# Moving two small operations off VectorE, a second row buffer, and an earlier expert load, in a fused attention and mixture-of-experts kernel

## The chip, the cores and the metric

The program runs on one core of a Trainium2 chip. A core has TensorE (PE in the profile), VectorE (DVE), ScalarE (ACT), GpSimd (POOL) and SyncE (SP), each with a program of its own, held together by semaphores. The metric is the time on the device of one execution in microseconds (us), lower is better.

## The reference, cut to what matters

A recurrent attention layer feeds a dense layer, which feeds a layer of eight experts of which each token uses one:

```
B, H, S, D = 4, 8, 768, 48
for t in range(S):
    cur = einsum('bhd,bhe->bhde', u * k[t], v[t])
    y[t] = einsum('bhd,bhde->bhe', r[t], state + cur)
    state = w[t] * state + einsum('bhd,bhe->bhde', k[t], v[t])
x = y as 3072 tokens of 384
h = x @ w_in                                  # 384 -> 2048
x = (max(h, 0) + alpha * min(h, 0)) @ w_out   # 2048 -> 384
logits = x @ w_gate                           # 8 experts
e = argmax(logits);  gate = softmax(logits)[e]
out = gate * (max(x @ w1[e], 0) @ w2[e])      # 384 -> 1024 -> 384
```

All is float32. The kernel gets that accuracy from float16 products by splitting each factor into a high and a low half and adding three products (high by high, high by low, low by high).

## The kernel before, in words

**Attention by chunks.** The 768 tokens of a batch element are worked in two halves of three chunks of 128. The decays are multiplied up along a chunk (`decays`, `inverses` on VectorE), keys and queries are scaled with them on GpSimd (`decayed_k`, `decayed_q`) and ScalarE (`decayed_keys`), and a chunk then takes three steps on TensorE: `scores`, `turn_k` (keys transposed) and `attend`, which adds to the running state (`state_add`) and makes the chunk's rows of y. `turn_x` transposes those rows for the dense layer. Between them VectorE masks the scores, makes the low halves (`att_low`, `low_k`, `low_x`), adds the state (`state`, after `decayed_state` has multiplied the old state `st` by the chunk's decay into `st_dec`) and finishes the rows (`y_rows`, which writes `ytok`). The values v arrive by DMA in `v_sb`; `v_high` (ScalarE) makes their high half `vh`, `v_low` (VectorE) the low half `vl`, both times 2^8. `row_products`, `row_weights` (GpSimd) and `row_sums` (VectorE, writes `c_sb`) make the term with u, and `diagonal` (GpSimd) multiplies it by v into `cv`.

**The dense layer in passes.** There are eight passes g of 16 steps f, one pass for each half of a batch element. At step f TensorE runs `hidden` for step f + 3 and `outputs` for step f; between the two a tile goes through ScalarE (`hidden_neg`, writes `neg`), VectorE (writes `gf`), ScalarE (`hidden_high`, `gh`) and GpSimd (`hidden_low`, `gl`). The attention of the next half lies between these steps: chunk c has its scores at f = 4c, its turned keys at 4c + 1, its attend at 4c + 2 and its turned rows at 4c + 3. TensorE, like every engine, takes its program in the written order, so whatever is late there holds all that follows.

**The gate.** At f = 2 of the next pass `rows_out` (ScalarE) copies a pass's three row tiles from PSUM to `xrow`; VectorE finds expert and place of each token, and GpSimd scatters the rows to DRAM at f = 12, 13 and 15 (`scatter`, queue of its own). `rows_out` waits until the scatters before it have landed, since there is one `xrow`. The first matmuls of `outputs` at f = 0 wait for `rows_out`, which empties their PSUM tiles.

**Expert weights.** From the end of pass 0 on, the 24 MB of expert weights also pass through the core: SP loads a piece into one of two stages (`load_hu`), ScalarE scales it and makes its high half (`unit_high`, lines 855 and 857), GpSimd its low half (`unit_low`, line 607), SP stores both to DRAM (`store_hu`). SP's program is one list, written out in `middle`: loads of the attention's inputs and pieces of expert weights stand in one order, and a load that waits holds all behind it. In `middle`, `load_tok(b, half, 1)` waits for `row_sums` of f = 10, and two stores and loads of expert pieces stand behind it.

**Experts.** After pass 7 the rows are read back, sorted by expert, and worked in tiles of 128 (`first`, `second`).

Of the kernel before, what the change touches and what calls it, by code (L numbers as in the profile page):

```python
# [24 lines left out]
ALU = mybir.AluOpType  # L25
# [7 lines left out]
DM = H * D  # L33
# [43 lines left out]
def build(nc, w, rk_in, rk_tok, v, u, w_in, alpha, w_out, w_out_t, w_gate, w_exp, out):  # L77
    ctx = ExitStack()
    with ctx:
# [57 lines left out]
        xrow = sb("xrow", [128, NC, ROWW], F32)  # L137
# [51 lines left out]
        t_a = sb("t_a", [128, REST, NE], F32)  # L189
        t_b = sb("t_b", [128, REST, NE], F32)  # L190
        t_row = sb("t_row", [128, REST], F32)
        t_last = sb("t_last", [128, REST], F32)
        t_exp = sb("t_exp", [128, REST], F32)
        t_x = sb("t_x", [128, REST], F32)
# [36 lines left out]
        late_cols = xrow[:, :, :].rearrange("p s n -> p (s n)")[:, 1024:1024 + 8 * NE]  # L231
        gcol = xrow[:, :, :].rearrange("p s n -> p (s n)")
# [23 lines left out]
        vl_done = sem("vl_done")  # L256
        wide_in = [sem(f"wide_in{i}") for i in range(5)]
# [93 lines left out]
        def _(sp):  # L351
# [107 lines left out]
            def middle(g, j):  # L459
# [64 lines left out]
        def _(pool):  # L524
# [52 lines left out]
            def row_weights(b, half, c):  # L577

                m, at = 6 * b + 3 * half + c, (half + c) % 2
                pool.wait_ge(rk_done, m + 1)  # L580
                pool.tensor_tensor(tok[:, at, 1, :], tok[:, at, 0, :], u_rep[:, :], ALU.mult).then_inc(ku_done, 1)

            def diagonal(b, half, c):
# [3 lines left out]
                pool.wait_ge(v_in[c], 16 * (2 * b + half + 1))  # L587
                if not (isinstance(m, int) and m < NC):
# [3 lines left out]
                                   ).then_inc(cv_done, 1)  # L592

            def scatter(g, j):

                if j == 0:
# [4 lines left out]
                                        in_=xrow[:, j, :], in_offset=None).then_inc(scattered, 16)  # L601
# [19 lines left out]
            row_weights(0, 0, 0)  # L621
            decayed_k(0, 0, 2)
            decayed_q(0, 0, 2)
            diagonal(0, 0, 0)
            for c in range(1, NC):
                row_products(0, 0, c)
                row_weights(0, 0, c)
                diagonal(0, 0, c)
# [3 lines left out]
            def body(b, first, last):  # L632
                for half in range(2):
# [4 lines left out]
                    for f in range(NF):  # L638
# [23 lines left out]
                        if not end:  # L662
                            if f in (3, 7, 11):
# [55 lines left out]
        def _(act):  # L719
# [34 lines left out]

            def turned_x(b, half, c, tile):
# [1214 lines left out]
```

## Time and profile before

| | us |
|---|---|
| median of 3 runs | 772.44 (772.15 to 773.25) |
| profiled execution | 773.2 |
| its span, first to last instruction | 771.5 |
| PE busy | 731.8 (95%) |
| DVE busy | 470.6 (61%) |
| POOL busy | 393.3 (51%) |
| ACT busy | 365.3 (47%) |

The passes of the dense layer fill the span from about 47 to 528 us; what lies ahead is the first half's attention and the weights' preparation, what lies behind is the experts. Busy is the time in which an engine works on an instruction. PE is busy nearly throughout, so the idle time of PE is what can be won without taking work from it; the other engines have idle time of their own that costs nothing by itself.

### The profile page before, as it was taken

What the parts mean: (1) busy time and instruction counts of PE and PEld (TensorE: products, weight loads), DVE (VectorE), ACT (ScalarE), POOL (GpSimd) and SP (SyncE); (2) the same over time, 40 slices, a digit from 0 to 9 for tenths busy, and PEclk for the clock granted to TensorE, in tenths of its full rate; (3) what the DMA queues carried; (4) which work ended last, traced back from release to release, by engine and by line L of the source; (5) the groups of instructions that cost most, each with busy time, mean ns of one, the idle gap of its engine ahead of it and who ended that gap; (6) DMA issues with size and microseconds to landing.
All of it is one profiled execution on the core that took longest, in us unless ns stands there. A gap on an engine that the chain in (4) does not pass through costs nothing.

```text
span 771.5 us, 17776 instructions
## 1 busy us (share of the span) xinstructions
PE 731.8 (95%) x6779; PEld 514.2 (67%) x6779; DVE 470.6 (61%) x970; ACT 365.3 (47%) x735; POOL 393.3 (51%) x379
## 2 busy tenths in 40 slices
PE   5899999999998999999999999998999999999996
PEld 3476655656655666665666666556788878878874
DVE  8898858778667777777787764645333323323321
ACT  3654566666656656647757665553122212212210
POOL 7454497778768759768777876252101111111111
PEclk9989999999999999999999999999999999999998
DMA  9928455465374663654644247994699776776773
GB/s 342 393 90 231 166 190 194 138 229 187 102 257 188 212 218 121 235 179 161 221 141 173 84 163 243 342 358 156 227 391 401 281 256 209 242 264 210 241 259 120
DMA packets 42695, 170.05 MB, mean 220 GB/s; under 512 B 5198, under 2 KB 13136, under 8 KB 37104
## 3 DMA queue, kind: packets, MB, share of 16 engines
q1 hardware_dynamic: 30160, 108.18, 39.5%
q10 hardware_dynamic: 8928, 50.51, 18.5%
q0 software_dynamic: 3520, 10.17, 3.4%
q8 instruction: 58, 0.95, 0.5%
q14 instruction: 29, 0.24, 0.1%
HBM read 132.30 MB, written 37.33 MB: 220 GB/s over the span
## 4 chain that ended last, share of the span: by engine, by line
PE 63%; POOL 9%; DMA 8%; DVE 6%; issue 6%; ACT 3%; SPq 1%; POOLq 0%; ACTq 0%; DVEq 0%
PE bank L1752 5%; PE bank L1754 5%; PE bank L1753 5%; PE bank L1743 5%; PE bank L1740 5%; PE bank L1741 5%; PE bank L1895 5%; PE bank L1897 5%; PE bank L1896 5%; PE bank L1861 4%; PE bank L1862 4%; PE bank L1863 4%; DMA arena<-w_exp_dram 3%; POOL act_buf L613 3%; DMA route_rows<-xrow,pos 2%
## 5 line engine op out<-in xcount | busy, mean ns | idle before, releaser
L613 POOL TENSOR_TENSOR act_buf<-act_buf 128x384 f16<-128x384 f32 x128 | 120.4, 940 | 138.9 <-ACT act_buf L809 137.8
L1306 DVE SCALAR_TENSOR_TENSOR act_buf<-neg,slope,bank 128x384 f32<-128x384 f32 x128 | 77.7, 607 | 91.6 <-ACT neg L802 90.9
L699 POOL DMA_INDIRECT out_dram<-neg,dest x28 | 27.6, 985 | 202.0 <-DVE neg L1569 202.0
L1752 PE MATMUL bank<-arena,act_buf 128*128 128x392 f16 x384 | 127.1, 331 | 2.4 <-ACT xrow L765 2.2
L1754 PE MATMUL bank<-arena,act_buf 128*128 128x392 f16 x384 | 126.9, 331 | 0.0
L1753 PE MATMUL bank<-arena,act_buf 128*128 128x392 f16 x384 | 126.9, 330 | 0.0
L1740 PE MATMUL bank<-xh,arena 128*128 128x384 f16 x384 | 125.1, 326 | 1.4 <-DVE arena L1038 0.8
L1741 PE MATMUL bank<-xl,arena 128*128 128x384 f16 x384 | 124.9, 326 | 0.0
L1861 PE MATMUL bank<-shared,arena 128*128 128x128 f16 x672 | 114.1, 219 | 2.2 <-DVE shared L1495 1.7
L1862 PE MATMUL bank<-shared,arena 128*128 128x128 f16 x672 | 114.1, 219 | 0.0
L1863 PE MATMUL bank<-shared,arena 128*128 128x128 f16 x672 | 114.1, 219 | 0.0
L802 ACT ACTIVATE neg<-bank 128x384 f32<-128x384 f32 x128 | 62.6, 489 | 105.2 <-PE bank L1743 104.9
L607 POOL TENSOR_TENSOR arena<-arena 128x768 f16<-128x768 f32 x52 | 89.0, 1712 | 0.0
L1743 PE MATMUL bank<-xh,arena 128*128 128x384 f16 x384 | 83.3, 326 | 0.0
L1495 DVE SCALAR_TENSOR_TENSOR shared<-bank,shared 128x512 f16<-128x512 f32 x56 | 38.7, 691 | 70.4 <-ACT shared L965 70.4
L965 ACT ACTIVATE shared<-bank 128x512 f16<-128x512 f32 x56 | 33.4, 597 | 86.0 <-PE bank L1863 86.0
L1895 PE MATMUL bank<-arena,shared 128*128 (+1 forms) x224 | 73.0, 326 | 1.1 <-issue 1.1
L1897 PE MATMUL bank<-arena,shared 128*128 (+1 forms) x224 | 73.0, 326 | 0.0
L1896 PE MATMUL bank<-arena,shared 128*128 (+1 forms) x224 | 73.0, 326 | 0.0
L1861 PEld LDWEIGHTS bank<-shared,arena 128*128 128x128 f16 x672 | 65.7, 98 | 2.7 <-DVE shared L1495 1.9
L809 ACT ACTIVATE act_buf<-act_buf 128x384 f16<-128x384 f32 x128 | 66.1, 516 | 2.2 <-DVE act_buf L1306 2.2
L1862 PEld LDWEIGHTS bank<-shared,arena 128*128 128x128 f16 x672 | 65.8, 98 | 0.4
(187 smaller groups left out, 1555.3 us busy)
## 6 DMA issues: line engine op xcount, KB each, us to landing
arena<-expert_split ACTq DMA_DIRECT2D x28, 1536.0 KB, 7.7
arena<-w_exp_dram SPq DMA_DIRECT2D x32, 768.0 KB, 6.3
expert_split<-arena SPq DMA_DIRECT2D x32, 768.0 KB, 4.4
arena<-expert_split SPq DMA_DIRECT2D x9, 1536.0 KB, 9.3
arena<-rk_in_dram SPq DMA_DIRECT2D x24, 512.0 KB, 6.4
arena<-rk_tok_dram SPq DMA_DIRECT2D x24, 384.0 KB, 3.7
arena<-w_dram SPq DMA_DIRECT2D x24, 256.0 KB, 6.4
shared<-route_rows ACTq DMA_DIRECT2D x31, 197.0 KB, 2.5
```

The lines of the kernel that those rows point to most:

```text
L613: pool.tensor_tensor(gl[:, f % 4, :], gf[:, f % 4, :], gh[:, f % 4, :], ALU.subtract).then_inc(gl_done, 1)
L1740: pe.matmul(at, wih[:, k, fs], xh[:, half, k, :], start=(k == 0), stop=False)
L1741: pe.matmul(at, wih[:, k, fs], xl[:, half, k, :], start=False, stop=False)
L1743: done = pe.matmul(at, wil[:, k, fs], xh[:, half, k, :], start=False, stop=(k == KD - 1))
L1752: pe.matmul(at, gh[:, f % 4, ts], woh[:, f, :], start=(f == 0), stop=False)
L1753: pe.matmul(at, gh[:, f % 4, ts], wol[:, f, :], start=False, stop=False)
L1754: last = pe.matmul(at, gl[:, f % 4, ts], woh[:, f, :], start=False, stop=(f == NF - 1))
L1861: pe.matmul(at, wh, x2h[:, n % 2, ks], start=(k == 0), stop=False)
L1862: pe.matmul(at, wh, x2l[:, n % 2, ks], start=False, stop=False)
L1863: last = pe.matmul(at, wl, x2h[:, n % 2, ks], start=False, stop=(k == KD - 1))
L1895: pe.matmul(at, hth[:, n % 2, fs], wh, start=(f == 0), stop=False)
L1896: pe.matmul(at, htl[:, n % 2, fs], wh, start=False, stop=False)
```

## The change

Five edits. `v_low` goes from VectorE to GpSimd; since GpSimd subtracts two tiles only, ScalarE first multiplies `v_sb` by 2^8 in place (a second instruction in `v_high`), and u is divided by 2^8 once at the start, so that `diagonal` may read the scaled v. `decayed_state` goes from VectorE, one instruction, to ScalarE, four instructions, and to other steps: f = 2 for chunk 0, and f = 6 and 10 behind `turned_x`. `xrow` gets two copies, so that `rows_out` waits for the scatters of two passes before. In `middle`, the third load of an expert piece stands ahead of `load_tok(b, half, 1)`. The tables of the last routing step move into `att_h` and `att_l`, which are free by then, to make room for the second `xrow`.

```
-        xrow = sb("xrow", [128, NC, ROWW], F32)
+        xrow = sb("xrow", [128, 2, NC, ROWW], F32)
...
@@ sync, middle
                 if b < B:
-                    load_tok(b, half, 1)
                     load_v(b, half, 1)
                 store_hu(j + 1)
                 load_hu(j + 3)
+                if b < B:
+                    load_tok(b, half, 1)
                 store_hu(j + 2)
                 load_hu(j + 4)
...
@@ gpsimd
+            def v_low(b, half, c):
+                pool.wait_ge(vh_done, 6 * b + 3 * half + c + 1)
+                pool.tensor_tensor(vl[:, c, :], v_sb[:, c, :], vh[:, c, :], ALU.subtract).then_inc(vl_done, 1)
...
                         if not end:
+                            if f in (1, 6, 8):
+                                v_low(nb, nh, (1, 6, 8).index(f))
...
@@ scalar, v_high
                 act.wait_ge(v_in[c], 16 * (2 * b + half + 1))
+                act.activation(v_sb[:, c, :], v_sb[:, c, :], ACT.Copy, scale=VS).then_inc(v_scaled, 1)
                 if not (isinstance(m, int) and m < NC):
                     act.wait_ge(y_ready, UP + m - 2)
-                act.activation(vh[:, c, :], v_sb[:, c, :], ACT.Copy, scale=VS).then_inc(vh_done, 1)
+                act.wait_ge(v_scaled, m + 1)
+                act.activation(vh[:, c, :], v_sb[:, c, :], ACT.Copy).then_inc(vh_done, 1)
...
+            def decayed_state(b, half, c):
+                act.wait_ge(pend_done, 6 * b + 3 * half + c + 1)
+                act.wait_ge(st_done, 5 * b + NC * half + c)
+                for p in range(NP):
+                    last = act.activation(st_dec[:, p, :], st[:, p, :], ACT.Copy, scale=pend[:, c, p:p + 1])
+                last.then_inc(dec_done, 1)
...
@@ scalar, rows_out
-                act.wait_ge(scattered, UPD + 16 * NC * g)
+                if g > 1:
+                    act.wait_ge(scattered, UPD + 16 * NC * (g - 1))
...
@@ scalar, body
+                            if f == 2 and nh == 1:
+                                decayed_state(nb, nh, 0)
                             if f % 4 == 2 and f > 3:
                                 turned_x(nb, nh, c, b_y)
+                                if c + 1 < NC and update(nh, c + 1):
+                                    decayed_state(nb, nh, c + 1)
...
@@ vector, mlp
-                        if f == 2:
-                            v_low(nb, nh, 0)
...
-                            if update(nh, c) and nh + c > 0:
-                                decayed_state(nb, nh, c)
                             y_rows(nb, nh, c, b_y)
```

Ahead of the passes the same two operations move: VectorE loses three low parts and two decayed states, ScalarE gets the two states (behind `turned_x` of chunks 0 and 1), GpSimd the three low parts.

SP's order in `middle`: the piece of before, in which `w_exp_dram` is a load of an expert piece, `expert_split` a store, `rk_tok_dram` the token products and `v_dram` the values.

```order
L403 DMA expert_split<-arena 128x2x1536
L392 DMA arena<-w_exp_dram 128x1536
L376 DMA arena<-rk_tok_dram 128x768
L387 DMA arena<-v_dram 128x384
L403 DMA expert_split<-arena 128x2x1536
L392 DMA arena<-w_exp_dram 128x1536
L403 DMA expert_split<-arena 128x2x1536
L392 DMA arena<-w_exp_dram 128x1536
```

Both the values and a store and a load of expert pieces stand behind the token products here. The same piece after the change:

```order
L404 DMA expert_split<-arena 128x2x1536
L393 DMA arena<-w_exp_dram 128x1536
L388 DMA arena<-v_dram 128x384
L404 DMA expert_split<-arena 128x2x1536
L393 DMA arena<-w_exp_dram 128x1536
L377 DMA arena<-rk_tok_dram 128x768
L404 DMA expert_split<-arena 128x2x1536
L393 DMA arena<-w_exp_dram 128x1536
```

The second store and the third load in the piece stand ahead of the token products; the values follow the store before them.

VectorE at f = 4 and 5 of pass 2, before (L1074 is `v_low`, L1147 `decayed_state`, L1172 `y_rows`):

```order
L1139 SCALAR_TENSOR_TENSOR ktok_l<-bank,ktok_h 128x512
L1074 SCALAR_TENSOR_TENSOR arena<-arena 128x384
L1185 MAX top<-xrow 128x8 x3
L1190 TENSOR_TENSOR ex<-xrow,top 128x24
L1193 MAX_INDEX topi<-top,xrow 128x8 x3
L1306 SCALAR_TENSOR_TENSOR act_buf<-neg,slope,bank 128x384
L1147 TENSOR_TENSOR st_dec<-st,pend 128x384
L1172 SCALAR_TENSOR_TENSOR ytok<-bank,cv 128x384
L1163 SCALAR_TENSOR_TENSOR st<-bank,st_dec 64x4x48 x2
L1118 TENSOR_REDUCE c_sb<-arena 128x8
```

The low part of v stands ahead of the step's `gf` (L1306), the decayed state ahead of `y_rows`. VectorE there after the change:

```order
L1168 SCALAR_TENSOR_TENSOR ktok_l<-bank,ktok_h 128x512
L1205 MAX top<-xrow 128x8 x3
L1210 TENSOR_TENSOR ex<-xrow,top 128x24
L1213 MAX_INDEX topi<-top,xrow 128x8 x3
L1326 SCALAR_TENSOR_TENSOR act_buf<-neg,slope,bank 128x384
L1192 SCALAR_TENSOR_TENSOR ytok<-bank,cv 128x384
L1183 SCALAR_TENSOR_TENSOR st<-bank,st_dec 64x4x48 x2
L1147 TENSOR_REDUCE c_sb<-arena 128x8
```

`y_rows` (`ytok`) follows the step's `gf` at once; neither the low part of v nor the decayed state stands ahead of it.

ScalarE at f = 6 and 7 of pass 2, before (L757 is `turned_x`, L855 and L857 an expert piece, L738 `v_high`):

```order
L757 ACTIVATE xh<-bank 128x3x128
L855 ACTIVATE arena<-arena 128x768
L857 ACTIVATE arena<-arena 128x768
L802 ACTIVATE neg<-bank 128x384
L809 ACTIVATE act_buf<-act_buf 128x384
L746 ACTIVATE att_h<-bank 128x512 x2
L738 ACTIVATE arena<-arena 128x384
L802 ACTIVATE neg<-bank 128x384
```

The expert piece follows `turned_x` at once. ScalarE there after the change (L777 is `decayed_state`, L751 and L755 `v_high`):

```order
L782 ACTIVATE xh<-bank 128x3x128
L777 ACTIVATE st_dec<-st,pend 128x96 x4
L881 ACTIVATE arena<-arena 128x768
L883 ACTIVATE arena<-arena 128x768
L828 ACTIVATE neg<-bank 128x384
L835 ACTIVATE act_buf<-act_buf 128x384
L763 ACTIVATE att_h<-bank 128x512 x2
L751 ACTIVATE arena<-arena 128x384
L755 ACTIVATE arena<-arena 128x384
L828 ACTIVATE neg<-bank 128x384
```

Four instructions stand ahead of the expert piece, and with it ahead of the next step's `neg`, and a second pass over v ahead of the step after that.

## Rows read from the trace of the kernel before

**Rows 1.** Stretches: busy us of each engine, instructions, PE clock, DMA share, GB/s.

```profile
0.00:60.00 60.00, 47.12 (x392) 31.85 (x393) 53.09 (x89) 30.03 (x57) 32.24 (x52) 0.89 0.69 265
60.00:500.00 440.00, 424.66 (x3436) 277.16 (x3435) 322.10 (x639) 274.98 (x567) 318.20 (x284) 1.00 0.55 191
```

**Rows 2.** Waits of PE, 60 to 500 us: waited for, us in total, times, longest.

```profile
PE bank L1666 <- DVE ytok L1172: 4.4, 5, 1.4
PE bank L1690 <- DVE ktok_l L1139: 3.7, 4, 1.6
PE bank L1672 <- DVE att_l L1133: 2.5, 3, 1.6
PE bank L1752 <- ACT xrow L765: 2.2, 2, 1.6
PE bank L1706 <- DVE att_l L1133: 0.9, 2, 0.4
```

**Rows 3.** Waits of ACT, whole span.

```profile
ACT arena L855 <- DMA arena<-w_exp_dram: 26.4, 6, 5.5
...
ACT xrow L765 <- DMA route_rows<-xrow,pos: 10.7, 5, 4.1
```

**Rows 4.** Chain of waits, pass 3: start us, us, what.

```profile
275.24 0.40 SPq L403
...
275.68 8.77 DMA arena<-w_exp_dram
```

**Rows 5.** Timeline, pass 2: start us, us, engine, line, operation [idle before, releaser].

```profile
204.87 1.96 POOL L607 TENSOR_TENSOR arena<-arena 128x768 f16<-128x768 f32 x1
...
210.88 0.55 DVE L1118 TENSOR_REDUCE c_sb<-arena 128x8 f32<-128x384 f32 x1 [0.73 <-POOL arena L581]
...
222.07 0.85 ACT L855 ACTIVATE arena<-arena 128x768 f32<-128x768 f32 x1 [5.47 <-DMA arena<-w_exp_dram]
```

**Rows 6.** Timeline around a turn of rows, pass 1.

```profile
162.14 1.25 DVE L1147 TENSOR_TENSOR st_dec<-st,pend 128x384 f32<-128x384 f32 x1
...
162.81 0.65 PE L1743 MATMUL bank<-xh,arena 128*128 128x384 f16 x3
...
163.91 0.33 PE L1666 MATMUL bank<-ident,ytok 128*128 128x128 f32 x1 [0.46 <-DVE ytok L1172]
```

**Rows 7.** One line: nanoseconds, least, median and most.

```profile
L1074 DVE SCALAR_TENSOR_TENSOR arena<-arena x24: 545/844/3297, 17.8 to 448.7; 128x384 f16<-128x384 f32 x24
```

**Rows 8.** Groups by line and shape: busy us, mean ns, idle before.

```profile
L613 POOL TENSOR_TENSOR act_buf<-act_buf 128x384 f16<-128x384 f32 x128 | 120.4, 940 | 138.9 <-ACT act_buf L809 137.8
...
L1074 DVE SCALAR_TENSOR_TENSOR arena<-arena 128x384 f16<-128x384 f32 x24 | 31.4, 1308 | 0.0
...
L729 ACT ACTIVATE shared<-shared,arena 128x128 f32<-128x128 f32 x96 | 30.4, 389 | 13.6 <-POOL shared L564 13.6
...
L1147 DVE TENSOR_TENSOR st_dec<-st,pend 128x384 f32<-128x384 f32 x16 | 15.2, 950 | 0.0
...
L738 ACT ACTIVATE arena<-arena 128x384 f16<-128x384 f32 x24 | 12.4, 515 | 4.5 <-DMA arena<-v_dram 4.5
...
L791 ACT ACTIVATE arena<-arena 128x3072 f16<-128x3072 f32 x2 | 5.5, 2749 | 0.0
...
L731 ACT ACTIVATE pend<-arena 128x4 f32<-128x4 f32 x24 | 4.7, 194 | 0.0
```

**Rows 9.** Timeline at f = 7 of pass 2.

```profile
195.28 0.49 ACT L802 ACTIVATE neg<-bank 128x384 f32<-128x384 f32 x1 [0.39 <-PE bank L1743]
...
197.72 0.69 DVE L1133 SCALAR_TENSOR_TENSOR att_l<-bank,att_h 128x512 f16<-128x512 f32 x1
...
199.23 0.60 PE L1672 MATMUL bank<-ident,shared 128*128 128x128 f32 x4
...
200.41 0.92 POOL L613 TENSOR_TENSOR act_buf<-act_buf 128x384 f16<-128x384 f32 x1 [2.28 <-ACT act_buf L809]
```

**Rows 10.** Timeline at the second attend ahead of the passes.

```profile
25.55 0.20 PE L1690 MATMUL bank<-arena,ktok_h 128*128 128x96 f16 x1 [1.42 <-DVE arena L1074]
```

More of the change, by code:

```diff
@@ L188, in build @@
         slot_no = sb("slot_no", [128, REST], F32)
[L189 to L194, printed above, removed]
+        late_tab = lambda tile: tile[:, :, :].rearrange("p h t -> p (h t)").bitcast(F32)[:, 0:REST * NE
+                                                                                         ].rearrange("p (s e) -> p s e", e=NE)
+        t_a, t_b = late_tab(att_h), late_tab(att_l)
+        t_row, t_last, t_exp, t_x = [att_h[:, :, :].rearrange("p h t -> p (h t)").bitcast(F32)[:, i:i + REST]
+                                     for i in range(REST * NE, REST * (NE + 4), REST)]
         seen = sb("seen", [128, TABLE], F32)
@@ L256, in build @@
         vl_done = sem("vl_done")
+        v_scaled = sem("v_scaled")
+        u_scaled = sem("u_scaled")
         wide_in = [sem(f"wide_in{i}") for i in range(5)]
@@ L586, in diagonal @@
                 pool.wait_ge(c_copied, UP + m + 1)
-                pool.wait_ge(v_in[c], 16 * (2 * b + half + 1))
+                pool.wait_ge(v_scaled, m + 1)
                 if not (isinstance(m, int) and m < NC):
@@ L600, in scatter @@
                                         out_offset=bass.IndirectOffsetOnAxis(ap=pos[:, j:j + 1], axis=0),
-                                        in_=xrow[:, j, :], in_offset=None).then_inc(scattered, 16)
+                                        in_=xrow[:, g % 2, j, :], in_offset=None).then_inc(scattered, 16)
             def unit_low(n):
@@ L624, in _ @@
             diagonal(0, 0, 0)
[L625 to L628, printed above, removed]
+            v_low(0, 0, 1)
+            row_products(0, 0, 1)
+            row_weights(0, 0, 1)
+            diagonal(0, 0, 1)
+            v_low(0, 0, 2)
+            row_products(0, 0, 2)
+            row_weights(0, 0, 2)
+            diagonal(0, 0, 2)
             decayed_k(0, 1, 0)
@@ L762, in rows_out @@
                 act.wait_ge(mm2_done, UP + NF * (g + 1))
[L763 removed]
+                if g > 1:
+                    act.wait_ge(scattered, UPD + 16 * NC * (g - 1))
                 for j in range(NC):
[L765 removed]
+                    act.activation(xrow[:, g % 2, j, 0:NW], b_o[j][:, 0:NW], ACT.Copy, scale=Y2OUT
                                    ).then_inc(row_done, 1)
@@ L861, in _ @@
             act.dma_start(alpha_sb[:, :], alpha).then_inc(alpha_in, 16)
+            act.wait_ge(const_in, 32)
+            act.activation(u_rep[:, :], u_rep[:, :], ACT.Copy, scale=1.0 / VS).then_inc(u_scaled, 1)
             decayed_keys(0, 0, 0)
@@ L1184, in gate_top @@
                 for j in range(NC):
-                    last = dve.max(top[:, j, :], lg[:, j, :])
+                    last = dve.max(top[:, j, :], lg(g)[:, j, :])
                 last.then_inc(gate_chain, 1)
@@ L1189, in gate_index @@
                 dve.wait_ge(gate_chain, K * g + 1)
-                dve.tensor_tensor(ex[:, :, :], lg, top[:, :, 0:1].to_broadcast([128, NC, NE]), ALU.subtract
+                dve.tensor_tensor(ex[:, :, :], lg(g), top[:, :, 0:1].to_broadcast([128, NC, NE]), ALU.subtract
                                   ).then_inc(ex_in, 1)
                 for j in range(NC):
-                    last = dve.max_index(topi[:, j, :], top[:, j, :], lg[:, j, :])
+                    last = dve.max_index(topi[:, j, :], top[:, j, :], lg(g)[:, j, :])
                 last.then_inc(gate_chain, 1)
```

35 lines of the change are left out of this document (9 added, 26 removed).

## The prediction

> **What bounds the kernel now.** I read the busy time by stretches first. From 60 to 500 us, the passes, PE is busy 424.66 of 440 us, VectorE 322.10, GpSimd 318.20 and ScalarE 274.98 [rows 1]. So PE's own work sets most of the time, and a change that takes no work from PE can win only PE's idle 15 us there, and what the first 60 us hold, where PE is busy 47.12 and VectorE 53.09 [rows 1]. The second view is the list of waits of PE in the passes: the turn of the rows waits for `ytok` five times, 4.4 us in all; `state_add` waits for the low half of the keys four times, 3.7 us; the turn of the keys waits for `att_low` three times, 2.5 us; `outputs` waits for `rows_out` twice, 2.2 us; `attend` waits twice, 0.9 us [rows 2]. VectorE is named in four of the five, ScalarE in one, GpSimd in none. The third view is ScalarE's waits: 26.4 us in six waits for a loaded expert piece, 10.7 us in five waits for scattered rows [rows 3]. The chain of waits tells why the piece is late: SP has stood at the token products, issues a store of 0.40 us at 275.24, and the load behind it takes 8.77 us [rows 4].
>
> A shown idle is smaller than the loss. Three matmuls of one form take 0.65 us together and one 0.33, so they start 0.16 apart [rows 6], and the last one's end hides another 0.16 us at each stop. I add 0.16 per stop.
>
> **The change, part by part, against the profiled execution (773.2 us; span 771.5).**
>
> *The third load.* In pass 2 `row_sums` ends at 211.43, and only then SP may go on; ScalarE gets its piece at 222.07, after 5.47 us of waiting, so it was there at 216.60 [rows 5]. The store that now stands first needs GpSimd's low half, which ends at 206.83 [rows 5]. Store 0.40 and load 8.77 [rows 4], with about half a microsecond of issuing, give 216.5: just in time at the old duration, and the token products no longer share the queue with it. Five of the six waits lie in passes 1 to 5, whose order changes; the one in pass 0 stays. While ScalarE stood, the next `neg` and so VectorE's `gf` and `ytok` stood behind it: that is the turn's wait. *The decayed state* adds to it in the odd passes: 1.25 us right before `ytok`, with PE idle 0.46 [rows 6]. Either edit alone would remove most of the five; together 4.4 + 5 x 0.16 = 5.2 us goes. What is late next is `ytok`'s other input, PE's own `attend`, and that is PE's time.
>
> *Two row buffers.* The wait for scattered rows goes, 2.2 + 2 x 0.16 = 2.5 us of PE. The copies then wait for PE's last outputs, which are over before `outputs` at f = 0. After both of those stops in passes 3 and 5 VectorE comes late to the masks as well; that is in the next term.
>
> *Low parts of v off VectorE.* The line takes 545 ns at the least, 844 in the median and 3297 at the most [rows 7], 1308 on the mean [rows 8]. In pass 1 it stands in the run ahead of the masks, and the turn of the keys waits 1.6 us; I take 1.3 of it, and the two smaller waits of that line, which follow the late rows. Of 2.5 + 3 x 0.16 = 3.0 us, 2.5 goes.
>
> The least and the most differ because GpSimd is at work beside it. The Trainium skill (SBUF — State Buffer, Who interferes with whom) says that a VectorE instruction with two SBUF inputs and a GpSimd instruction that reads SBUF cannot run together, and the second waits for the first to end; the 545 to 3297 ns agree. The page speaks for the removal and against the 24 new reads on GpSimd: that is the second rival below.
>
> *What does not change, or grows.* `state_add`'s 3.7 us: its long stop is in pass 0, behind ScalarE's copy of the last dense weights, and now a second pass over v stands ahead of that copy, 0.515 us [rows 8], of which VectorE's lighter list gives half back. The other three stand behind VectorE's reciprocals and stay. I add 0.5. `attend`'s 0.9 stays.
>
> *New work on ScalarE.* A decayed state is four instructions of 128 x 96. The nearest rows: 389 ns for 128 x 128 with a scale from a tile, 194 for 128 x 4 [rows 8]; so 0.8 to 1.6 us for four, and I take 1.2, nearer the 128-column row, since instructions of a kind overlap somewhat. That is 16 x 1.2 = 19 us, and 24 x 0.515 = 12 us for v, 32 us in all on an engine that waits for PE most. Where it stands: in f = 6 of seven passes, f = 2 of four and f = 10 of three, 14 places, ahead of the next `neg`. ScalarE was idle 0.39 us there, so `neg` comes 0.8 later; behind it VectorE's `att_low` ends at 198.41 and PE turns the keys at 199.23, 0.82 us of slack [rows 9]. It just fits. At 1.6 us each place would cost 0.4. I charge 0.07 for each, 1.0 us in all, because at f = 2 the slack is thinner. At f = 2 of the even passes the removed wait for rows covers part of it.
>
> *New work on GpSimd.* A low part is an instruction of the shape and types of L613, 0.94 us [rows 8]; 24 make 23 us. At f = 6 and 8 GpSimd waited 2.28 us for its next `gh` [rows 9], and no wait of PE of any length names it [rows 2]. Cost nothing; if the cover were gone, each would delay `gl` by 0.94.
>
> *Start.* PE waits 1.42 us for a low part of v on VectorE at 25.55 [rows 10]. That goes, but ScalarE's decayed state and second pass over v, 1.7 us, now stand ahead of its 2.75 us weight copy [rows 8], and the third chunk's `att_high` comes behind that. I take half, 0.7; it could be 1.4 or a loss of 0.5.
>
> Sum: 5.2 + 2.5 + 2.5 + 0.7 - 0.5 - 1.0 = 9.4 us. 773.2 - 9.4 = 763.8 for a profiled execution. That one lay 0.8 above the median, 772.44, so the forecast for the median is **763.0**.
>
> **Rivals.**
>
> *The third load still comes late.* The estimate puts it in time by 0.1 us. If the load is as slow again and GpSimd's low half comes later behind the new low part at f = 8, ScalarE still waits, and the even passes' two stops stay, about 2.6 of the 5.2 us: 765.6. For: the DMA time of 8.77. Against: less stands in front of it.
>
> *The port.* The new reads of GpSimd hold up the two-input operations that VectorE keeps, by up to 0.94 us. If it hits the three stops of `state_add` that stay and the two of `attend`, 5 x 0.94 = 4.7: 767.7. For: the 3297 ns of one low part. Against: the low parts stand at f = 1, 6 and 8, and those stops come at f = 10.
>
> *A higher clock at the start.* The mean clock of the first 60 us is 0.89 [rows 1], so PE ran some 13 us of them (0.11 / 0.5 x 60) at the lower of its two levels, 1.2 GHz, and 6.6 us of work were lost by it. With fewer stops about half of that may go: 3 us more, 760. Against: earlier work can as well leave PE idle longer.
>
> *ScalarE becomes the pace* (the other side). One mechanism: at the 14 places the four instructions push `neg`, and with it `gf`, the masks and the keys' turn. It decides where their time exceeds 0.39 + 0.82 = 1.2 us, exactly my price. Were the slack of VectorE not there, because it is held elsewhere, 1.6 us each would cost 14 x 1.2 = 17 us in place of the 1.0 charged: 779; half of that would end at 771.
>
> *It doesn't do what it says*: the stops only move to the next thing that is late, at the same PE work: 771 to 774. Against: each stop has its own releaser, and behind it PE runs without a gap.
>
> **How the numbers follow.** Chances: the forecast 0.56 (761 to 765.5), late load 0.12, port 0.10, clock 0.08, ScalarE as the pace 0.08 (half of it slower than before), no effect 0.06. A measurement of this kernel tells 0.2%, 1.5 us, from no change. Faster: 0.56 + 0.12 + 0.10 + 0.08 + 0.01 = 0.87; the same: 0.07; slower: 0.06. The range runs from a gain at the start beyond the clock rival to past the port: 758 to 769.
>
> **What would show it.** In the profile after: ScalarE's wait for expert pieces falls from 26.4 us to one of 3 to 5; its wait for scattered rows, and PE's for `rows_out`, are gone; PE's waits for `ytok` are gone; those for the low half of the keys remain, some 4 us; VectorE is busy about 47 us less (31.4 and 15.2 [rows 8]), ScalarE 32 more, GpSimd 23 more. Four of the state's instructions take 1.2 us. Wrong it would be if PE stopped in other places, above all in the keys' turn at f = 5 behind a late `neg`, or if GpSimd appeared among PE's releasers.

## The result, and the profile after

The changed kernel takes 765.38 us (median of 4 runs, 762.61 to 767.68) against 772.67 before (4 runs, 772.15 to 773.25): a ratio of 0.9889, with a 95% interval of 0.9866 to 0.9911. The forecast was 763.0 in a range of 758 to 769. The profiled execution is the fastest of the four, 762.61 us with a span of 760.5; it lies 10.9 us under the profiled span of before, more than the medians do, and the last section says why.

The busy time of the same two stretches, with the columns of [rows 1]:

```profile
0.00:60.00 60.00, 44.86 (x395) 31.93 (x396) 47.99 (x82) 35.52 (x75) 36.32 (x56) 0.94 0.68 265
60.00:500.00 440.00, 433.21 (x3500) 283.75 (x3499) 292.22 (x618) 302.28 (x649) 330.43 (x308) 1.00 0.59 200
```

In the passes PE now idles 6.8 of 440 us where it idled 15.3, VectorE is busy 292 where it was 322, ScalarE 302 where it was 275. PE's waits there, against [rows 2]:

```profile
PE bank L1697 <- DVE ktok_l L1168: 4.3, 4, 2.3
PE bank L1713 <- DVE att_l L1162: 0.9, 2, 0.4
PE bank L1747 <- DVE arena L1072: 0.8, 1, 0.8
PE bank L1688 <- DVE xl L1137: 0.5, 1, 0.5
PE bank L1679 <- DVE att_l L1162: 0.3, 1, 0.3
```

The turn of the rows and the wait for `rows_out` are gone from the list, the turn of the keys (L1679) has 0.3 us of its 2.5 left. What leads is `state_add`'s wait for the low half of the keys, 4.3 us where it was 3.7. ScalarE's waits, against [rows 3]:

```profile
ACT xrow L791 <- PE bank L1761: 4.7, 7, 1.1
...
ACT arena L881 <- DMA arena<-w_exp_dram: 3.1, 1, 3.1
```

Of the six waits of [rows 3] for an expert piece one is left, in pass 0, and `rows_out` waits for PE's last outputs in place of the scattered rows.

Where the time went can be read from three starts in PE's timeline that both kernels have: the first hidden product, and the first output product (f = 0) of pass 1 and of pass 7.

| us | before | after | difference |
|---|---|---|---|
| start to the first hidden product | 38.26 | 37.37 | -0.89 |
| from there to the first output of pass 1 | 79.67 | 80.26 | +0.59 |
| **from there to the first output of pass 7** | **368.07** | **357.53** | **-10.54** |
| from there to the end | 285.47 | 285.37 | -0.10 |

The two ends of the bold row, before and after:

```profile
117.93 0.34 PE L1752 MATMUL bank<-arena,act_buf 128*128 128x392 f16 x1
486.00 0.33 PE L1752 MATMUL bank<-arena,act_buf 128*128 128x392 f16 x1 [0.62 <-ACT xrow L765]
```

```profile
117.63 0.34 PE L1759 MATMUL bank<-arena,act_buf 128*128 128x392 f16 x1
475.16 0.33 PE L1759 MATMUL bank<-arena,act_buf 128*128 128x392 f16 x1
```

Nearly all of the gain lies in six passes in a row, and in both kernels TensorE's granted clock is 1.00 in them. So this stretch is the measure for the experiments: it leaves out the start, where the clock falls in some executions. It is read from one execution of each kernel.

### The profile page after: what moved, and what is told of

It reads as the page before. It is cut to its first block, busy times and chain, and to the rows that moved or that the text cites. A ratio compares the mean times of both kernels' runs of the same rounds, so it can differ in the third digit from the quotient of the medians.

```text
span 760.5 us, 17871 instructions
## 1 busy us (share of the span) xinstructions
PE 727.3 (96%) x6779; PEld 514.3 (68%) x6779; DVE 429.1 (56%) x930; ACT 392.3 (52%) x824; POOL 405.3 (53%) x403
## 3 DMA queue, kind: packets, MB, share of 16 engines
q1 hardware_dynamic: 30160, 108.18, 40.7%
## 4 chain that ended last, share of the span: by engine, by line
PE 65%; POOL 11%; DVE 7%; issue 7%; DMA 4%; ACT 4%; SPq 0%; POOLq 0%; ACTq 0%; DVEq 0%
PE bank L1759 5%; PE bank L1761 5%; PE bank L1760 5%; PE bank L1750 5%; PE bank L1747 5%; PE bank L1748 5%; PE bank L1902 5%; PE bank L1904 5%; PE bank L1903 5%; PE bank L1868 4%; PE bank L1869 4%; PE bank L1870 4%; POOL act_buf L621 3%; POOL arena L615 3%; DMA arena<-rk_in_dram 2%
## 5 line engine op out<-in xcount | busy, mean ns | idle before, releaser
L621 POOL TENSOR_TENSOR act_buf<-act_buf 128x384 f16<-128x384 f32 x128 | 118.5, 925 | 120.8 <-ACT act_buf L835 120.1
L714 POOL DMA_INDIRECT out_dram<-neg,dest x28 | 27.6, 984 | 201.8 <-DVE neg L1576 201.8
L615 POOL TENSOR_TENSOR arena<-arena 128x768 f16<-128x768 f32 x52 | 85.5, 1645 | 0.0
```

What stands on the lines that cost most here:

```text
L621: pool.tensor_tensor(gl[:, f % 4, :], gf[:, f % 4, :], gh[:, f % 4, :], ALU.subtract).then_inc(gl_done, 1)
```

## The experiments

All are edits of the changed kernel. The stretch is that of the bold row; a median stands where a kernel was timed more than once. In three kernels the clock fell to its lower level inside the stretch, once in e10 and e11 and three times in e7, for 3.4 us each time, which costs 1.7; in brackets stands the stretch without that.

| kernel | stretch, us | over the changed | median, us | ratio to before (95%) |
|---|---|---|---|---|
| before | 368.07 | +10.54 | | |
| changed | 357.53 | | 765.38 | 0.9889 (0.9866 to 0.9911) |
| e1 load back | 359.68 | +2.15 | 768.64 | 0.9911 (0.9879 to 0.9943) |
| e2 decayed state back | 357.50 | -0.03 | 763.67 | 0.9875 (0.9851 to 0.9900) |
| e3 both back | 361.59 | +4.06 | 769.75 | 0.9955 (0.9929 to 0.9980) |
| e4 one row buffer | 360.76 | +3.23 | 770.07 | 0.9935 (0.9912 to 0.9958) |
| e5 low parts of v back | 358.75 | +1.22 | 765.51 | 0.9887 (0.9859 to 0.9914) |
| e6 start back | 357.56 | +0.03 | 766.43 | 0.9882 (0.9851 to 0.9914) |
| e11: e3 and e4 | 369.12 (367.4) | +11.59 (9.9) | 777.08, one run | |
| e10: e3, e4 and e5 | 370.47 (368.8) | +12.94 (11.2) | 781.24, one run | |
| e12 state in 8 pieces | 365.36 | +7.83 | 772.33 | 0.9967 (0.9941 to 0.9993) |
| e7 state in 16 pieces | 387.32 (382.2) | +29.79 (24.7) | 793.64 | 1.0227 (1.0189 to 1.0265) |
| e8 two moves | 352.99 | -4.54 | 759.41 | 0.9802 (0.9773 to 0.9832) |
| e9 three moves | 353.78 | -3.75 | 758.82 | 0.9794 (0.9764 to 0.9825) |

**The load and the decayed state (e1, e2, e3).**

```diff
# e1, SP (middle)              # e2, VectorE at f = 5, 9 (and off ScalarE in the passes)
+    load_tok(b, half, 1)      +  decayed_state(nb, nh, c)
     load_v(b, half, 1)           y_rows(nb, nh, c, b_y)
     store_hu(j + 1)           # e3: both
     load_hu(j + 3)
-    load_tok(b, half, 1)
```

> The changed kernel with one thing put back: SP issues the token products' load of the second chunk before the store and load of the expert piece again; decayed state, low parts of v and both row buffers stay as changed. Theory (the prediction's: stops of PE add up, and either of the two edits, load or decayed state, removes most of the five stops at the turn of the rows): ScalarE's wait for expert pieces goes from 3.1 us back to 20 or more, but VectorE is free of the decayed state, so the turn's wait for ytok comes back with at most 1 us in all, and the time is at most 1.5 us above the changed kernel (765 to 767). Rival one (the late load alone makes the stops in the even passes): two stops, about 2.6 us, return, 768. Rival two (the load did all of it): all five stops, 5.2 us, return, 770.5.

With the load back, ScalarE's waits for pieces add up to those of before [rows 3], and PE's turn of the rows waits twice:

```profile
ACT arena L880 <- DMA arena<-w_exp_dram: 26.4, 6, 4.9
```

```profile
PE bank L1672 <- DVE ytok L1191: 1.3, 2, 0.8
```

Of ScalarE's 23 us of new waiting, 2.15 us reach PE's time. There are two stops, both in the even passes, as rival one has it, with 2.15 us for its 2.6; the theory's 1 us of waiting at the most did not hold.

> The changed kernel with the decayed state of the passes (14 places) back on VectorE, ahead of the sum that writes ytok; the start, the load, the row buffers and the low parts of v stay as changed. Theory (either edit alone removes most of the stops): the piece is in time, so ScalarE hands over its results early, VectorE has 1.25 us more in front of ytok at the places where it was PE's own attend that it waited for; the turn's wait returns with 0 to 1.5 us in all, ScalarE is 16 us less busy, time 764.5 to 767. Rival one (the decayed state made the stops of the odd passes): three stops of 0.6 to 0.9 and their hidden 0.16 return, 2.5 us, 768. Rival two (ScalarE's new work is what holds the changed kernel back): the time falls by 1 to 2 us, 763.5 or less.

In e2 no stop at the turn of the rows is left, and the stretch is that of the changed kernel: with the piece in time, VectorE's decayed state lies in front of a `ytok` that waits for PE's own `attend` anyway. (VectorE waits there for 16.7 us in 19 waits in the changed kernel, for 2.7 in 5 in e2.) The median of e2, 763.67 against 765.38, is near rival two's, but the runs of e2 had the higher clock (0.988 to 0.994, against 0.985 to 0.992), and in the stretch nothing is gained: the theory holds.

> The changed kernel with both put back: the token products' load ahead of the expert piece, and the decayed state of the passes on VectorE. Theory: the five stops at the turn of the rows return, 4.4 us of shown idle and 5.2 us of time, 770 to 771; if either edit alone costs little, this sum is far more than the two single runs added. Rival one (the two edits act on different stops): the time above the changed kernel is the sum of the two single runs, within 1 us. Rival two (the stops came from late rows and the low parts of v, which stay as changed): less than 2 us is lost.

```profile
PE bank L1679 <- DVE ytok L1196: 3.0, 5, 0.7
```

All five stops are back, with 3.0 us and 4.06 in the stretch for the theory's 4.4 and 5.2, where the single runs give 2.15 and 0. So the prediction's "either edit alone" holds for the load, which alone removes all five (e2), and by half for the decayed state, which alone removes the three of the odd passes (e1).

**The row buffers (e4).**

```diff
+    act.wait_ge(scattered, UPD + 16 * NC * g)
-    if g > 1:
-        act.wait_ge(scattered, UPD + 16 * NC * (g - 1))
...  # and buffer 0 in place of g % 2 everywhere
```

> The changed kernel with one row buffer in use: ScalarE's copies of a pass's output rows wait again until all rows of the pass before are scattered; the rest as changed. Theory: ScalarE's wait for scattered rows (10.7 us in five waits before) and PE's wait for the copied rows (2.2 us in two) return, with the late masks behind them; 2.5 to 3.5 us lost, 768 to 769. Rival one (the wait is hidden because ScalarE is earlier for other reasons): PE's wait for the rows stays away and less than 1 us is lost. Rival two (the scatters are later than before, because GpSimd has the low parts of v): more than two stops, 4 to 6 us lost, 770 or more.

PE's waits in the passes:

```profile
PE bank L1678 <- DVE att_l L1161: 1.6, 4, 0.6
PE bank L1758 <- ACT xrow L790: 1.0, 2, 0.5
```

PE's two stops for the rows return, and three more at the turn of the keys, behind low halves that come late after the rows: 3.23 us in the stretch. The theory holds.

**The low parts of v (e5).**

```diff
+    if f in (2, 4, 8): v_low(...)     # VectorE, after the f-th gf
-    if f in (1, 6, 8): v_low(...)     # GpSimd
```

> The changed kernel with the low parts of v of the passes (21 instructions) back on VectorE, where they stood, as a plain difference of the scaled v and its high part; ScalarE's second pass over v, the start, the loads, the decayed state and both row buffers stay as changed. Compared by the time from the first output product of pass 1 to that of pass 7 as well (368.1 us before, 357.5 changed), which leaves the start out. Theory (prediction: 2.5 us, one big stop in pass 1 and two small ones at the turn of the keys): that turn's wait for att_low returns with 2 to 3 us, VectorE is 25 to 30 us busier, the passes take 2 to 3 us more, 767.5. Rival one (the big stop in pass 1 came from the late rows as well): less than 1 us. Rival two (VectorE and GpSimd hold each other up): the passes lose 4 us or more, spread over stops that did not name this line.

```profile
PE bank L1687 <- DVE att_l L1160: 1.6, 1, 1.6
```

The one stop in pass 1 is back with its 1.6 us; the two smaller stops of that wait are not. In the changed kernel 0.3 us of the big one is left (L1679), so it grew by 1.2, and the stretch loses 1.22: less than the theory's 2 to 3. The two smaller ones belong to the late rows (e4). The same instruction on the two engines, ns at the least, the median and the most, on VectorE in e5 and on GpSimd in the changed kernel:

```profile
L1171 DVE TENSOR_TENSOR arena<-arena x21: 548/845/1323, 48.1 to 439.4; 128x384 f16<-128x384 f32 x21
```

```profile
L600 POOL TENSOR_TENSOR arena<-arena x24: 912/917/1096, 16.6 to 441.8; 128x384 f16<-128x384 f32 x24
```

The Trainium skill (GPSIMD Engine Reference, Engine selection) advises VectorE for an elementwise operation on a tile and calls GpSimd about twice as slow for two inputs. The least times agree loosely (548 against 912), the medians do not (845 against 917): among this kernel's other work most of VectorE's lead is gone, as far as the profile's spans on GpSimd go, which are rough.

**Do the parts add up? (e10, e11).** Singly put back, e3, e4 and e5 make 8.5 of the 10.5 us.

> The changed kernel with three edits put back: token products ahead of the expert piece, decayed state on VectorE and one row buffer; the low parts of v stay on GpSimd. Theory (late rows and late expert piece add to one another, since both hold ScalarE ahead of the same copies): the stretch from pass 1 to pass 7 takes 366 to 367, that is more than the 364.8 that the single runs add up to, and most of the excess lies in pass 2. Rival one (the excess comes with the low parts of v on VectorE): 364.5 to 365.2 here.

> The changed kernel with all four edits of the passes put back at once: token products ahead of the expert piece, decayed state on VectorE, one row buffer, low parts of v on VectorE (ScalarE's second pass over v and the start stay as changed). The stretch from the first output product of pass 1 to that of pass 7 took 368.1 us before, 357.5 in the changed kernel; put back one by one (load and state together) it took 361.6, 360.8 and 358.8, which adds up to 8.5 of the 10.5 us. Theory (the edits' stops hang together: a late row makes the next copies and masks late, and what is late on VectorE adds to it): the stretch takes 367 to 368.5. Rival one (they add up, and the other 2 us come from what this kernel doesn't put back): 365.5 to 366.5. Rival two (ScalarE's second pass over v costs time when the rest is late too): 369 or more.

PE's waits in e11, and the stretch behind its longest stop (columns of [rows 1]):

```profile
PE bank L1678 <- DVE ytok L1195: 5.3, 4, 2.0
...
PE bank L1764 <- ACT xrow L789: 1.7, 2, 0.9
```

```profile
226.00:233.00 7.00, 5.94 (x27) 3.28 (x28) 4.80 (x8) 5.02 (x13) 5.92 (x6) 0.76 0.38 118
```

Of the 4.3 us by which e11 lies over the sum of e3 and e4, 1.7 are the clock: behind the stop of 2.0 us it stood at its lower level for half of 7 us ((1 - 0.76) x 7 = 1.7). The other 2.6 bring the stretch to 367.4, just above the theory's 366 to 367. ScalarE's waits for pieces and rows in e3, e4 and e11:

```profile
ACT arena L880 <- DMA arena<-w_exp_dram: 25.0, 6, 4.7
```

```profile
ACT xrow L790 <- DMA route_rows<-xrow,pos: 8.9, 5, 2.9
```

```profile
ACT arena L879 <- DMA arena<-w_exp_dram: 27.3, 6, 6.1
...
ACT xrow L789 <- DMA route_rows<-xrow,pos: 11.0, 5, 3.4
```

With both undone each wait is longer than alone, 6.1 against 4.7 for the longest piece and 3.4 against 2.9 for the longest wait for rows, and the turn of the rows stops for up to 2.0 us, where it was 0.7. The size is the theory's, but that the edits lengthen one another is not shown.

In the even passes the stop follows the landing of the third load: in pass 2 the piece lands 40.99 us after the pass's first output product in e3, 41.79 before and 42.38 in e11, and the stops are 0.63, 1.43 and 2.03. The load's own time differs between executions: over passes 1 to 5 it adds up to 40.7 us in e3, 42.4 in e11 and 42.7 before. Pass 1 shows what that makes, since one row buffer costs nothing there (60.39 us in e4 as in the changed kernel): the load took 8.61 us in e11 and 7.84 in e3, the stop 1.22 and 0.58, and 0.64 of the 2.6 us lie in that pass.

Pass 2 has 1.2 of the 2.6, by the starts of passes 2 and 3, so that most of it lies there did not come true; its load was issued 0.63 us later in e11 than in e3 and took 0.76 longer. And by the medians nothing is missing: e3, e4, e5 and e6 lie 4.4, 4.7, 0.1 and 1.0 us over the changed kernel, 10.2 in all, the 53 runs of before (median 774.20) 8.8. So slower loads in one execution are a rival that these runs do not rule out.

With e5 on top (e10):

```profile
PE bank L1772 <- ACT xrow L787: 4.2, 2, 3.1
PE bank L1686 <- DVE ytok L1197: 3.9, 4, 1.8
PE bank L1692 <- DVE att_l L1154: 1.8, 2, 1.6
```

As it ran, e10 lies in rival two's range; at the upper clock it is 368.8, between that range and the theory's. 8.5 + 2.6 make 11.1 of its 11.2 us, but not pass by pass: pass 4 is 0.4 us longer than in the changed kernel, where in e11 it is 1.9, with a load of 7.88 against 9.03 us. e10 lies 0.7 over before; ScalarE's second pass over v, which e10 keeps, is the main thing that before does not have, but no run takes it away alone, so these 0.7 stay open. What e10 does show is that the edits of the passes together make the whole gain of the stretch.

**How near ScalarE is to the edge (e7, e12).**

```diff
     for p in range(NP):
+        for i in range(0, 2 * D, w):          # w = 48 in e12, 24 in e7
-        last = act.activation(st_dec[:, p, :], st[:, p, :], ...)
+            last = act.activation(st_dec[:, p, i:i + w], st[:, p, i:i + w], ...)
```

> The changed kernel with every decayed state of the passes made in 16 instructions of 128 x 24 in place of 4 of 128 x 96, all on ScalarE, at the same 14 places: the suspected cost made larger, the same result. The four instructions hold the next neg up for 1.06 us in the profile of the changed kernel; sixteen would take about 3 to 3.5. Theory (the prediction's rule: from 1.2 us on each place costs PE what lies above it): 14 x 2 = 28 us lost, 790 or more, with PE's stops at the turn of the keys at f = 5 and 9 or at the hidden products. Rival one (there is more room on ScalarE than the prediction counted, 2 us and more at each place): at most 14 us lost. Rival two (the room is at f = 6 and 10 large and at f = 2 small): only the four places at f = 2 stop PE, 4 x 2 = 8 us lost.

```profile
PE bank L1682 <- DVE att_l L1165: 21.8, 13, 2.0
```

Twelve of the 13 stops are new, at the turn of the keys, one for each of the 12 places in the stretch; the 13th, 0.3 us in pass 1, the changed kernel has too, and the two places in pass 0 show none. So the theory holds, and the prediction's rival of the other side names the stops rightly: 24.7 us without the clock for 2.22 us more at each of 12 places, 2.06 a place, of which 0.16 is the hidden part of a stop: 1.9 of the 2.22 came through. The expectation of e12 below read 2.5 a place from it, the three falls of the clock included, and so no room; that was wrong.

> The changed kernel with every decayed state of the passes made in 8 instructions of 128 x 48, on ScalarE, at the same 14 places (12 of them in the stretch from the first output product of pass 1 to that of pass 7, which takes 357.5 us in the changed kernel). Four instructions hold the next instruction up for 1.06 us, sixteen for 3.28; eight should take 1.8 to 1.9. With sixteen the stretch took 387.3 us, 2.5 us more at each of the 12 places, though each was only 2.2 us later: that leaves no room beyond the 1.06. Theory (the prediction's room of 1.2 us): 12 x (1.85 - 1.2 + 0.16) = 10 us at the most, fewer where the stop is shorter than its hidden 0.16: the stretch takes 364 to 368. Rival one (there is room, but sixteen pieces hold up something else behind them, ScalarE's cuts of the expert pieces): 360 or less. Rival two (no room at all, the changed kernel's own 1.06 us cost PE time already): 368 to 370.

```profile
194.44 1.90 ACT L779 ACTIVATE st_dec<-st,pend 128x48 f32<-128x48 f32 x8
196.24 0.83 ACT L884 ACTIVATE arena<-arena 128x768 f32<-128x768 f32 x1
```

```profile
PE bank L1700 <- DVE ktok_l L1171: 5.8, 4, 2.3
PE bank L1682 <- DVE att_l L1165: 3.9, 10, 0.5
```

Eight pieces hold ScalarE 1.80 us (196.24 - 194.44), 0.74 more than four, and the stretch grows by 7.83, 0.65 a place: nine of the 12 places stop PE at the turn of the keys, the three at f = 10 lengthen `state_add`'s wait (5.8 us for 4.3). Less the hidden 0.16, 0.5 of the 0.74 came through. Both kernels agree: the room ends 0.25 (e12) to 0.3 us (e7) above the 1.06, at about 1.35 us. The theory holds; the prediction had 1.2.

**The start (e6).**

```diff
+    v_low(0, 0, c) and decayed_state(0, 0, c) on VectorE, where they stood
-    the same on GpSimd and ScalarE
```

> The changed kernel with the work ahead of the passes put back: the three low parts of v and two decayed states of the first half on VectorE, where they stood; the passes as changed. Theory (prediction: the start gives 0.7 us, between 1.4 gained and 0.5 lost): the first hidden product starts 0 to 1.5 us later than the 37.4 us of the changed kernel's profile, at equal granted clock, and the median is 0.7 us higher. Rival one (the changed start makes TensorE's clock fall less often, and that is most of what the start gives): runs with a mean granted clock of 0.992 and more become rarer than in the changed kernel's own runs, and the median rises by 3 us. Rival two (the start is worth nothing, or less): within 0.3 us of the changed kernel or faster at equal clock.

The first hidden product starts at 38.44 us in place of 37.37, with the clock at its upper level up to there in both: 1.07 us, the theory's side. In the four other kernels that have the changed start, with the clock at its upper level too (e2, e5, e8, e9), it starts at 36.55 to 37.53 us, so executions differ by as much, though all of them lie before e6. But e6 keeps ScalarE's second pass over v, and so it does not tell what the whole changed start gives against before. Before, the product starts at 38.26 us with a clock of 0.91 up to there, and in the three kernels with the changed start and that clock (e1, e4, e10) at 38.31 to 39.17. The median's 1.05 us cannot tell it from the clock.

**Two and three moves (e8, e9).**

```diff
# VectorE, e8 and e9
-    if not last and f == 11:
+    if not last and f == (10 if start else 9):
         inverses(b + 1, half, 0)
# ScalarE in pass 0, e8 and e9: w_out_high(1) from f == 7 to f == 9
# SP ahead of the passes, e9 alone
+    load_w(1, 0, 2)
     store_hu(0)
```

> The changed kernel with two moves against the stops that are left in the passes: VectorE's reciprocals of the next half's first chunk from f = 11 (where they stand ahead of the low parts that PE waits for at f = 12 to 14) to f = 9, behind the new state, where VectorE idles 2.3 us; in pass 0 to f = 10. And ScalarE's copy of the last dense weights (2.75 us) in pass 0 from f = 7 to f = 9. Theory (PE's stops add up, each with its hidden 0.16): of state_add's 4.3 us in four and attend's 0.9 in two waits at most 0.8 stays; 4.3 + 0.9 + 6 x 0.16 - 0.8 = 5.4 us less, less 0.5 for gf of f = 10 coming late: 760.5 against 765.4, and the passes from 1 to 7 in 354 against 357.5. Rival one (the wait moves on: another stop takes its place): at most 2 us gained. Rival two (also the clock stays up in pass 0, since the stop of 2.3 us goes): 3 us more, 757.

```profile
PE bank L1747 <- DVE arena L1072: 2.1, 1, 2.1
...
PE bank L1697 <- DVE ktok_l L1168: 0.3, 1, 0.3
```

`state_add`'s 4.3 us fell to 0.3 and `attend`'s 0.9 to nothing. In the stretch lay 2.1 of the 4.3 (three stops of 0.69; that of 2.3 is in pass 0), the 0.9 and the 0.3 of the turn of the keys, which is gone too; the stretch lost 4.54. One stop grew, the first hidden product of pass 1 behind the late decays, from 0.8 to 2.1, ahead of the stretch. So the theory holds with a piece of rival one.

> The kernel with the two moves of the run before, and a third one against the stop that grew in it: the load of the decays for the third chunk of the second half (256 KB), which SP issues at 107.5 us behind a store that waits for GpSimd's low parts, goes ahead of that store, behind the load of v; VectorE waited 3.3 us for it and PE 2.1 us, at half the granted clock for the 3.4 us behind it. Theory (the stops of PE add up, and a stop that is long lets the clock fall): the wait for the decays goes, 2.1 + 0.16 and about 1.5 us of clock: 3.5 us less, 756 against 759.4. Rival one (VectorE's reciprocals or GpSimd's keys are late next, at f = 1 to 2 of pass 1): 1 to 2 us gained, 758. Rival two (the earlier load holds up those behind it in the queue, above all the expert piece's): nothing gained.

```profile
PE bank L1759 <- ACT xrow L791: 0.9, 1, 0.9
PE bank L1679 <- DVE att_l L1162: 0.6, 1, 0.6
...
PE bank L1697 <- DVE ktok_l L1168: 0.3, 1, 0.3
```

That wait is gone, and two new ones stand in pass 1, 0.9 and 0.6. The median moves by 0.6 us, inside the intervals; the new stops are what rival one says, its 1 to 2 us of gain are not shown. Either kernel is faster than the changed one, and 2% faster than before.

## Why the prediction was right

The mechanism was right: the stops that it names went, and PE's time fell with them. That the sum came near is in part luck: three terms and the charge were off by 0.7 to 1.3 us each, in both directions. The median came out 2.4 us above the 763.0, the profiled execution 1.2 under the 763.8.

- *The load and the decayed state*, 5.2 us: 4.06 in e3. The late-load rival did not happen: no piece was late in passes 1 to 5. There was more room than the prediction's 0.1 us: in pass 2 the third load was issued 27.6 us after the first output product (32.9 before) and took 5.8 us in place of the 8.77 of [rows 4]. That rival's stops were the right two, with 2.15 us for its 2.6.
- *Two row buffers*, 2.5 us: 3.23. The late masks behind the rows were put down to the next term; they belong here.
- *Low parts of v*, 2.5 us: 1.22. This term was mis-sized: only its stop in pass 1 is its own, for which the prediction had 1.3.
- *Together*: 8.7 us were forecast for everything behind the start (9.4 less the start's 0.7), 10.05 were gained (10.54 and 0.10, less 0.59). The single edits account for 8.5 of it; whether the stops, which the sum treated as independent, lengthen one another or the loads of those executions differed stays open.
- *The hidden part of a stop*, 0.16 us: the stretch has nine stops fewer (15 before, 6 after) and 8.80 us less of shown waiting, and it became 10.54 shorter, so 0.19 for each stop. The row of 0.33 us in [rows 6] is of another form than the three matmuls that it is set against, but a single one of theirs takes 0.33 us too.
- *ScalarE's charge*, 1.0 us: nothing, by e2. Four instructions take 371 ns each, near the 389 of the wider row [rows 8], but start 0.27 us apart and hold the next one up for 1.06, under the room. In pass 2 the state, a cut of a piece, `neg`, `gf`, the low half and the turn follow on one another, and PE (L1679, 196.99) starts without a wait behind a low half that ended at 196.69:

```profile
190.92 1.17 ACT L777 ACTIVATE st_dec<-st,pend 128x96 f32<-128x96 f32 x4
...
191.99 0.84 ACT L881 ACTIVATE arena<-arena 128x768 f32<-128x768 f32 x1
...
193.60 0.47 ACT L828 ACTIVATE neg<-bank 128x384 f32<-128x384 f32 x1
...
194.11 0.61 DVE L1326 SCALAR_TENSOR_TENSOR act_buf<-neg,slope,bank 128x384 f32<-128x384 f32 x1 [2.40 <-ACT neg L828]
...
196.00 0.69 DVE L1162 SCALAR_TENSOR_TENSOR att_l<-bank,att_h 128x512 f16<-128x512 f32 x1
...
196.99 0.38 PE L1679 MATMUL bank<-ident,shared 128*128 128x128 f32 x2
```

- *`state_add`*, 0.5 us more: its waits grew from 3.7 to 4.3 us. *Start*, 0.7 us: 0.89 in the profiles, but not shown. Up to the first hidden product the clock was 1.00 in the changed kernel and 0.91 before, and with 0.91 the changed start is no earlier than that of before (e6 above); e6's 1.07 leaves the second pass over v in. *The clock at the start*: it stood at 0.94 in the first 60 us of the profiled execution (0.89 in [rows 1]), but at 0.88 to 0.94 in the other kernels with that start, so this was chance; the rival's 3 us are in no median.
- *Chances*: half of 0.08 is 0.04 for slower, where the prediction adds up 0.06. And four runs do not tell 1.5 us from nothing here: those of the changed kernel lie 5 us apart.
- *The port*: not seen. In the changed kernel:

```profile
L621 POOL TENSOR_TENSOR act_buf<-act_buf 128x384 f16<-128x384 f32 x128 | 118.5, 925 | 120.8 <-ACT act_buf L835 120.1
...
L600 POOL TENSOR_TENSOR arena<-arena 128x384 f16<-128x384 f32 x24 | 22.2, 924 | 0.0
...
L777 ACT ACTIVATE st_dec<-st,pend 128x96 f32<-128x96 f32 x64 | 18.6, 371 | 0.0
...
L755 ACT ACTIVATE arena<-arena 128x384 f16<-128x384 f32 x24 | 12.6, 523 | 2.3 <-ACT arena L751 0.4
L751 ACT ACTIVATE arena<-arena 128x384 f32<-128x384 f32 x24 | 12.4, 516 | 4.0 <-DMA arena<-v_dram 4.0
```

`gl` (L621) takes 925 ns where it took 940 [rows 8], and in the passes no wait of PE names GpSimd. GpSimd's 24 new instructions take 22.2 us, but its busy time rose by 12.0 only (393.3 to 405.3): its other instructions got shorter. With the decayed state back on VectorE (e2) the same instructions of GpSimd keep it busy for 409.9 us. And of the 24 low parts of before the three with no GpSimd instruction beside them took 545 to 549 ns, the 21 others 840 to 3297. The Trainium skill (SBUF — State Buffer, Who interferes with whom) has the two engines hold each other up in either direction; the trace fits that, since two groups of VectorE's two-input operations are gone.
- *Busy times*: VectorE 41.5 us less (47 said), ScalarE 27.1 more (32 said). Busy time counts overlapping instructions once: the 64 of the state (L777) last 23.7 us by their mean and count for 18.6. A price per instruction is too high by that where instructions of a kind follow one another.

## What to carry to other kernels

A wait of 26 us off the critical path was worth 2.15 us alone and about twice that with the work that stood beside it: price an edit by the stops of the engine that bounds the time. Where a stop ends with a load, the load's own time is in it, so parts that miss their sum in single executions need more of them before they are said to hang together. Work can be moved for nothing to an engine that waits (e2), up to a room that can be read beforehand (here 1.2 us in front of one `neg`, and 1.35 by the runs); beyond it each place pays nearly the full addition. And where few stops are left, moving one group of instructions out of the way of each (e8) gave nearly half of what the whole rearrangement gave.

## What the runs showed that was not expected

The four runs of the changed kernel spread over 5 us, and those of before nearly 8 us when it was run again beside the experiments (769.94 to 777.61 in 53 runs). The mean granted clock goes with it: 0.992 in the run of 762.61 us, 0.985 in that of 767.68. Span times clock is 753.5 to 755.5 us for the four, a spread of 2. So most of the changed kernel's spread is clock, and its profiled execution had more of it than the median run; that is why the two profiles differ by 10.9 us and the medians by 7.3. For the 53 runs of before the product still spreads by 7.1 us (761.5 to 768.6), so there the clock explains little.

One place shows how much is chance. In pass 0 PE stops for 2.3 us behind `ktok_l`, at 80.2 us in the changed kernel and at 82.9 in e4. The stretches around it (columns of [rows 1], the clock third from the end), of the changed kernel and of e4:

```profile
78.00:84.00 6.00, 3.76 (x54) 3.18 (x55) 4.88 (x12) 3.31 (x10) 4.67 (x5) 1.00 0.74 303
84.00:90.00 6.00, 6.00 (x48) 3.94 (x47) 3.18 (x4) 2.18 (x5) 3.13 (x4) 1.00 0.07 10
```

```profile
78.00:84.00 6.00, 3.75 (x37) 2.53 (x36) 4.12 (x10) 4.55 (x6) 2.65 (x4) 0.98 0.88 358
84.00:90.00 6.00, 6.00 (x46) 4.49 (x47) 3.41 (x5) 1.58 (x6) 2.02 (x2) 0.74 0.02 5
```

The same stop, as long in both; in e4 the clock goes to its lower level right behind it, for (0.02 + 0.26) x 6 x 2 = 3.4 us, and costs 1.7; in the changed kernel it stays up. It fell there in seven of the eleven profiles with this stop, and in neither of the two (e8, e9) without it. From 60 to 500 us all 14 profiles together have 17 stops of 1.99 to 3.07 us, and the clock fell behind 13 of them, as in e11; behind the shorter ones, of up to 1.81 us, it never did. The Trainium skill (TensorE: Matmul & The Clock Gate, Part 1: The HAM clock gate) says that the gate watches activity in a window that runs free and that no kernel starts; by that rule one and the same stop can fall either way, and the trace agrees. A gain of 1% here needs the stretch between two marks in the trace, not the median of four runs.
